# Attention, a soft mixture of experts and a gated layer on one core: the token softmax of the last tiles in two groups, the first tile in halves

**Profiler page.** One profiled execution on the slowest core, in us unless ns is written; L12 is line 12 of the kernel. 1 busy time (PEld: TensorE's weight loads), 2 busy tenths in 40 slices (PEclk: granted clock), 3 DMA queues, 4 the chain that ended last, 5 costly groups with the idle time before them and its releaser, 6 DMA issues.

```text
span 428.2 us, 9709 instructions
## 1 busy us (share of the span) xinstructions
PE 417.2 (97%) x3479; PEld 337.6 (79%) x3479; DVE 233.1 (54%) x695; ACT 214.9 (50%) x607; POOL 70.0 (16%) x112
## 2 busy tenths in 40 slices
PE   7899999999999999999999999999999999999996
PEld 6688888888888887544778888888888888888885
DVE  4558686677669755321675435444444444444532
ACT  3878776878777731002874343443434344343441
POOL 1233133222313310100792000000000000000000
PEclk9999999999999999999999999999999999999999
DMA  9957998898799479999900001010100001010101
GB/s 177 266 143 248 241 253 230 224 261 215 231 243 253 136 251 343 356 387 402 392 35 17 33 2 49 0 49 0 49 0 26 23 0 49 0 49 0 49 1 51
DMA packets 75556, 61.37 MB, mean 143 GB/s; under 512 B 57856, under 2 KB 57856, under 8 KB 75520
## 3 DMA queue, kind: packets, MB, share of 16 engines
q1 hardware_dynamic: 73440, 60.37, 46.8%
q10 hardware_dynamic: 2080, 0.52, 0.7%
HBM read 56.16 MB, written 4.72 MB: 142 GB/s over the span
## 4 chain that ended last, share of the span: by engine, by line
PE 87%; DVE 5%; ACT 4%; issue 2%; DMA 1%; POOL 0%; DVEq 0%; ACTq 0%
PE probs_turned L1094 23%; PE out_turned L1094 22%; PE scores L865 7%; PE probs_turned L874 4%; PE out_turned L890 4%; PE scores L1080 4%; PE routes L921 3%; PE scores L1017 3%; PE scores L1037 3%; PE out_turned L894 3%; ACT probs L442 2%; PE turns L905 2%; PE turns L848 2%; PE turns L838 2%; PE routes L945 1%
## 5 line engine op out<-in xcount | busy, mean ns | idle before, releaser
L781 DVE SCALAR_TENSOR_TENSOR g<-u,scores 128x512 f32<-128x512 f32 x71 | 48.8, 688 | 101.7 <-ACT u L490 101.6
L495 ACT ACTIVATE g_hi<-g 128x512 fp32r<-128x512 f32 x71 | 44.9, 633 | 114.8 <-PE out_turned L1094 114.4
L442 ACT ACTIVATE probs<-probs,rowmin 128x128 f32<-128x128 f32 (+1 forms) x160 | 62.0, 391 | 5.8 <-DVE rowmin L584 5.8
L1094 PE MATMUL probs_turned<-w_out_hi,g_hi 128*128 128x512 f32 x144 | 57.2, 397 | 0.5 <-DVE g_lo L787 0.4
L1094 PE MATMUL probs_turned<-w_out_hi,g_lo 128*128 128x512 f32 x144 | 56.1, 390 | 0.0
L1094 PE MATMUL out_turned<-w_out_hi,g_lo 128*128 128x512 f32 x144 | 56.1, 389 | 0.0
L1094 PE MATMUL out_turned<-w_out_hi,g_hi 128*128 128x512 f32 x144 | 56.0, 389 | 0.0
L787 DVE TENSOR_TENSOR g_lo<-g,g_hi 128x512 fp32r<-128x512 f32 x71 | 53.6, 755 | 3.8 <-ACT g_hi L495 3.8
L1094 PE MATMUL probs_turned<-w_out_lo,g_hi 128*128 128x512 f32 x144 | 55.5, 395 | 0.0
L1094 PE MATMUL out_turned<-w_out_lo,g_hi 128*128 128x512 f32 x144 | 54.7, 389 | 0.0
L490 ACT ACTIVATE u<-scores 128x512 f32<-128x512 f32 x71 | 41.3, 581 | 0.9 <-PE scores L1080 0.9
(11 more groups left out here) (152 smaller groups left out, 647.1 us busy)
## 6 DMA issues: line engine op xcount, KB each, us to landing
weight_ring<-in_moe_w_dram SPq DMA_DIRECT2D x30, 1024.0 KB, 7.5
out_dram<-y SPq DMA_DIRECT2D x18, 256.0 KB, 2.0
q_in<-in_q_dram SPq DMA_DIRECT2D x16, 256.0 KB, 4.6
v_in<-in_v_dram SPq DMA_DIRECT2D x16, 256.0 KB, 4.2
weight_ring<-in_moe_w_in_dram SPq DMA_DIRECT2D x8, 512.0 KB, 13.0
weight_ring<-in_moe_w_out_dram SPq DMA_DIRECT2D x8, 512.0 KB, 13.7
k_in<-in_k_dram SPq DMA_DIRECT2D x14, 256.0 KB, 4.6
weight_extra<-in_moe_w_dram SPq DMA_DIRECT2D x2, 1024.0 KB, 8.2
```

What stands on the lines that cost most here:

```text
L442: act.activation(probs[0:R, m % 2, h, :], probs[0:R, m % 2, h, :], ACT.Exp, bias=rowmin[0:R, m % 2, h:h + 1], scale=-1.0, accum_out=rsum[0 ...
L495: act.activation(g_hi[:, p % 2, :], g_sb[:, p % 4, :], ACT.Copy).then_inc(ghi_ready, 1)
L781: dve.scalar_tensor_tensor(out=g_sb[:, p % 4, :], in0=u_sb[:, p % 2, :], scalar=6.0, in1=bank[p % 4], op0=ALU.min, op1=ALU.mult).then_inc( ...
L1094: return pe.matmul(bank[4 + kk][:, :], g[:, p % 2, i * CHUNK + kk * P:i * CHUNK + (kk + 1) * P], w[:, c, :], start=(p == 0 and i == 0 and ...
```

**Old kernel.**

- median of 3 runs: 430.66 us (430.58 to 431.96)
- profiled execution, its own time: 429.92 us
- span of the profiled execution: 428.2 us
- granted clock, mean over the span: 1.000
- busy share PE, DVE, ACT, POOL: 97%, 54%, 50%, 16%
- attention up to its last product: 0 to 157.2 us
- from there to the first w1 product: 157.2 to 168.1 us

**Task.**

```python
# q, k, v: (4, 8, 576, 64); window 128, ALiBi bias
attn = softmax(mask(q @ k.T / 8 + bias))          # per batch and head
x = (attn @ v) as rows of 512                     # 2304 tokens x 512
logits = x @ phi                                  # 32 slots, 8 experts x 4
d = exp(logits - logits.max(0)); d /= d.sum(0) + 1e-9      # softmax over all tokens
slot_input = d.T @ x                              # 32 x 512
slot_out[e] = relu(slot_input[e] @ w1[e]) @ w2[e] # 512 -> 1024 -> 512
c = softmax(logits, axis=1)                       # softmax over the slots
y = c @ slot_out
h = y @ w_in;  out = (h * clip(h + 3, 0, 6) / 6) @ w_out   # 512 -> 2048 -> 512
```

**Change tried.**

1. **Softmax over tokens.** Batches 0 to 2 keep their steps, as groups 0 to 2. The last batch is split: group 3 is tiles 15 to 18, group 4 is tile 19. The running maximum is now kept by `keep_max`, one DVE operation of 128x128 after each tile's `route`, instead of `slot_part`. The maximum itself is the stationary operand of `spread_max`, so the diagonal matrix and two small operations go; `soften` does the exponentials ahead of the factor.
2. **Order at the end.** `turn_o(18)` and `route(18)` move ahead of `attend(38)`; DVE routes tiles 18 and 19 ahead of scaling them; group 3's steps run between those of tile 19. Group 3 and 4 have banks of their own. The last sum is of one tile. New fillers stand between the steps.
3. **Masked slots.** `x_held` is indexed so that tiles 15 to 19 take entries 0 to 4, and `slot_masked` lies on entries 5 and 6. POOL zeroes it once group 2 is summed and all logits are done.
4. **First tile.** q and k of tile 0 are loaded, turned and copied in halves of four heads; `scores(0)` needs only the first halves; DVE copies the first half of k. DVE's copy of tile 1's k moves from step 1, behind mask(1), to step 0, ahead of merge(1). SP issues one transfer more, ACT's queue one more.

```diff
+        def load_half_heads(eng, src, dst, first_landed, landed):
+            for i, done in enumerate((first_landed, landed)):
+                eng.dma_start(dst[:, 0, i * UH:(i + 1) * UH, :], src[0, i * UH:(i + 1) * UH, 0:P, :].rearrange(
+                    "h p d -> p h d")).then_inc(done, 16)
...
-                        sp.wait_ge(slots_summed, BATCHES)
+                        sp.wait_ge(slots_summed, GROUPS)
...
-            pool.wait_ge(slots_summed, BATCHES)
+            pool.wait_ge(slots_summed, BATCHES - 1)
+            pool.wait_ge(logit_done, NT)
             pool.memset(slot_m[:, :], 0.0).then_inc(late_zeroed, 1)
...
+            dve.wait_ge(k_half_turned, 1)
+            dve.tensor_copy(k_t[:, 0, 0:2, :], ps_b[:, 0:CHUNK].rearrange("p (a m) -> p a m", m=P))\
+               .then_inc(k_half_copied, 1)
...
+            def keep_max(n):
+
+                R = rows_of(n)
+                dve.wait_ge(logit_done, n + 1)
+                wait(dve, part_step, n)
+                dve.tensor_tensor(partmax[0:R, :, :], partmax[0:R, :, :], logits[0:R, n, :].unsqueeze(1)
+                                  .broadcast_to([R, QUADS, SLOTS]), ALU.max).then_inc(part_step, 1)
...
-                if m == 1:
+                if m == 0:
 
                     dve.wait_ge(k_turned, 2)
                     dve.tensor_copy(k_t[:, 1, :, :], k_bank(1)[:, :].rearrange("p (a m) -> p a m", m=P))\
...
+            invert(NT - 2)
+            route(NT - 2)
+            keep_max(NT - 2)
+            normalise(NT - 2)
+            invert(NT - 1)
+            slot_max(BATCHES - 1)
+            slot_shift(BATCHES - 1)
+            route(NT - 1)
+            keep_max(NT - 1)
+            normalise(NT - 1, 0, KC // 2)
+            slot_max(BATCHES)
+            normalise(NT - 1, KC // 2, KC // 2)
+            slot_shift(BATCHES)
+            slot_sum(BATCHES - 1)
+            slot_sum(BATCHES)
...
+            turn_half(q_in, ps_a, 0, q_half_in, q_half_turned)
+            turn_half(k_in, ps_b, 0, k_half_in, k_half_turned)
+            pe.wait_ge(q_half_copied, 1)
+            turn_half(q_in, ps_a, 1, q_ld[0], q_turned)
+            occupy(1, bank[5])
+            for m in range(UNITS + 1):
                 if m == 0:
                     scores(0)
+                    turn_half(k_in, ps_b, 1, k_ld[0], k_turned)
+                    occupy(2, bank[5])
                     scores(1)
-                    occupy(1, bank[5])
...
+                if m == UNITS:
+                    occupy(2, bank[3])
+                    turn_o(NT - 2)
+                    route(NT - 2)
                 if 2 <= m <= UNITS:
                     attend(m - 2)
...
+            attend(UNITS - 1)
+            turn_max(BATCHES - 1)
+            occupy(3, bank[3])
+            spread_max(BATCHES - 1)
+            route(NT - 1)
+            turn_o(NT - 1)
+            occupy(1, bank[3])
+            sum_slots(BATCHES - 1)
+            occupy(2, bank[3])
+            turn_max(BATCHES)
+            occupy(2, bank[4])
+            spread_max(BATCHES)
+            occupy(3, bank[4])
+            sum_slots(BATCHES)
```

More of the change, by code:

```diff
@@ L183, in k_bank, with held @@
             return ps_b if n < 2 else ps_a
+        def held(n):
+            return (n - (NT - TILES)) % XRING
         def rows_of(n):
@@ L656, in _, with slot_max @@
-            for m in range(LAST):
+            def keep_max(n):
[4 more added lines that the diff above has]
+                                  .broadcast_to([R, QUADS, SLOTS]), ALU.max).then_inc(part_step, 1)
+            def slot_max(g):
+                dve.wait_ge(cmax_turned, g + 1)
+                new, old = g % 2, 1 - g % 2
+                dve.tensor_reduce(gmax[:, 0, new:new + 1], max_bank(g)[:, 0:P], AX.X, ALU.max).then_inc(gmax_ready, 1)
+                dve.wait_ge(gmax_ready, g + 1)
+                wait(dve, acc_done, g - 1)
+                dve.tensor_tensor(gmax[:, 1, new:new + 1], gmax[:, 0, old:old + 1], gmax[:, 0, new:new + 1],
+                                  ALU.subtract)
@@ new lines, in slot_shift, with slot_sum @@
+            def slot_shift(g):
+                first, tiles = group(g)
+                dve.wait_ge(cmax_spread, g + 1)
+                wait(dve, slots_summed, min(g, BATCHES - 1))
+                dve.tensor_tensor(soft[:, soft_at(g), :], logits[:, first:first + tiles, :],
+                                  max_bank(g)[:, 0:SLOTS].unsqueeze(1).broadcast_to([P, tiles, SLOTS]),
+                                  ALU.subtract).then_inc(shifted, 1)
+            def slot_sum(g):
+                dve.wait_ge(slots_summed, g + 1)
+                dve.wait_ge(scaled, g + 1)
+                wait(dve, acc_done, g)
+                dve.scalar_tensor_tensor(out=acc[:, :], in0=acc[:, :], scalar=gmax[:, 1, g % 2:g % 2 + 1],
+                                         in1=sum_bank(g), op0=ALU.mult, op1=ALU.add).then_inc(acc_done, 1)
@@ L657, in _ @@
+            for m in range(UNITS):
                 if batch_at(m, GMAX_AT) is not None:
                     slot_max(batch_at(m, GMAX_AT))
-                if m < UNITS:
-                    merge(m)
-                    mask(m)
-                if m == 1:
+                merge(m)
+                mask(m)
+                if m == 0:
                     dve.wait_ge(k_turned, 2)
@@ L944, in sum_slots @@
+            def sum_slots(g):
+                first, tiles = group(g)
+                pe.wait_ge(softened, g + 1)
+                pe.wait_ge(normed, first + tiles + (g == BATCHES))
+                if g < BATCHES - 1:
+                    pe.wait_ge(logit_done, TILES * g + 7)
+                for n in range(first, first + tiles):
+                    t, R = n % TILES, rows_of(n)
                     for j in range(QUADS):
-                        ins = pe.matmul(ps_col[SLOTS * j:SLOTS * (j + 1), :], soft[0:R, t, :],
-                                        x_held[0:R, n % XRING, j, :], start=(t == 0), stop=(t == TILES - 1),
-                                        tile_position=(0, SLOTS * j))
+                        ins = pe.matmul(sum_bank(g)[SLOTS * j:SLOTS * (j + 1), :], soft[0:R, t, :],
+                                        x_held[0:R, held(n), j, :], start=(n == first),
+                                        stop=(n == first + tiles - 1), tile_position=(0, SLOTS * j))
```

208 lines of the change are left out of this document (93 added, 115 removed).

**Estimate beforehand.** PE, 97% busy, was taken as the bound, with gains only at attention's two ends. First tile -1.0, loop 0, end -2.3, loads +0.2 gave -3.1 us: 427.6 from the median 430.66, range 425.8 to 429.7.

**Outcome.** Change in run time: -1.0%.

The changed kernel takes 426.1 us (median of 7, 425.88 to 428.6) for 430.66 us before (7 runs, 430.49 to 431.96): ratio 0.9899, interval 0.9885 to 0.9914. That is 4.56 us less; forecast were 3.1 less, 427.6 us, in a range of 425.8 to 429.7. The profiled execution took 426.3 us with a span of 424.5, against 429.92 and 428.2. So the two traces account for 3.7 us, and 0.8 us of the difference of the medians is not in them (experiment 1).

A forecast was written before the change was run, and what follows sets the result against it.

The forecast's parts named there:

- The end of attention: From the last attends to w1: early tile 18 and a short last chain start w1 sooner, -2.3 us (-1.6 to -3.0).
- The first tile: Start of attention: halves of q and k and the moved copy let exps(1) start earlier, -1.0 us (-0.2 to -1.4).
- the loop: Attention's loop: keep_max's cost at uncovered merges and the return at batch ends cancel, 0 us (-0.8 to +1.2).
- wait for tile 1's k or tile 2's loads: Rival at the start: these loads come 0.5 us late and the first tile gives nothing; 428.6 us, chance 0.10.
- uncovered merges: Attention's loop: four merges without cover each pass on 0.15 to 0.27 us of keep_max, 0.7 us in all.
- The return at the batch ends: Last three uncovered merges: keep_max holds 0.34 us less than slot_part, PE sees at most 0.28; 0.8 us back over three.
- fourth uncovered merge, merge(6): Merge at 28.44 us, counted among four without cover: its exponentials end 0.06 us before PE turns them.
- POOL and keep_max: Rival in the loop: selects and keep_max lock each other out; 431.3 us or, behind both selects, 439.5; chance 0.08.
- cheap hop chain: End of attention: tile 19's spread to sums taken as 1.0 us, its sums as 0.4 us for 1.42.
- the fillers' cover: End of attention: if DVE is always ready first, new fillers cost 0.3 to 0.7 us each; included in the sum.
- Loads: Weights behind attention: loads come 0.9 us earlier, products 2.3, so +0.2 us is lost (0 to +1.3).
- the cap: Rival behind w1: the loads limit the end, then worth only 1.0 us; 428.7 us, chance 0.14.

The follow-up runs named there:

- experiment 1: Changed kernel with the first tile as before (whole loads, k of tile 1 copied in step 1): 428.18 us, ratio to before 0.9946.
- experiment 2: Changed kernel with only DVE's copy of tile 1's k moved back behind mask(1): 426.04 us, ratio to before 0.9896.
- experiment 4: Changed kernel with the keep_max of tiles 0 to 14 done twice: 428.23 us, ratio to before 0.9948.
- experiment 3: Changed kernel with slot_part in place of keep_max for the first three batches, slot_max still shorter: 427.03 us, ratio to before 0.9917.
- Experiment 9: Changed kernel with turn_o(18) and route(18) behind the last attend again, split kept: 429.03 us, ratio to before 0.9959.
- experiment 5: Changed kernel with the last batch as one group of five tiles again, fillers fitted to it: 426.00 us, ratio to before 0.9899.
- experiment 6: Changed kernel with POOL's zeroing of slot_masked behind the last sums again: 426.30 us, ratio to before 0.9894.
- experiments 7: Changed kernel with sixteen of the eighteen fillers at the end of attention left out: 428.20 us, ratio to before 0.9924.
- Experiment 10: Changed kernel with seven of the eighteen fillers at the end left out: 426.17 us, ratio to before 0.9891.

**Why the prediction was right, point by point.**

The time, 426.1, lies in the stated range (425.8 to 429.7), near its lower edge, and 0.1 under the range that the prediction gave its own forecast (426.2 to 428.9). The end of attention came out as argued. The first tile gave less than forecast and the loop more, for reasons that the prediction did not have; that these errors cancel in part is luck.

**First tile: the mechanism was right in its first half, wrong in its second.** The halves land ahead of the filler's end and merge(0) comes 1.1 us earlier (forecast 1.3). The prediction said that merge(1) would not keep this and that exps(1) would gain because "DVE has no copy behind mask(1) any more, so scores(2) can start when tile 1's q is copied (10.0) and not at 12.06". This step failed: scores(2) have 0.8 us of slack, and the moved copy only delays merge(1) and with it exps(1), by 0.36 us (experiment 2). The gain is what the halves bring less this. It is 0.7 us against the profiled execution and at an equal clock, some 1.3 against an execution whose clock rises as late as in experiment 1. No wait for tile 1's k or tile 2's loads appeared, so that rival is out.

**Loop: the term was mis-sized.** Cost, where and how often were right: 0.29 us an operation, three uncovered merges at 0.27 (forecast four, 0.7 in all), dose and place confirmed by experiment 4. The return at the batch ends was the error: capped at the 0.28 us that PE was seen to wait there, times three, 0.8, it was 0.42 each, 1.26 in all. That makes -0.44 for the term's 0; the other 0.39 of the measured 0.83 is the stall in the trace of before. Which hop carries each 0.42 was not taken apart further than "slot_part" (experiment 3). The forecast's fourth uncovered merge, merge(6), does pay (0.33 us) when the old first tile is back, and its cover in the changed kernel comes from merge(5), which DVE no longer starts half a microsecond late (experiment 1): the prediction had no such term, and the returns at the batch ends are there with either first tile.

**POOL and keep_max.** All 20 keep_max of the changed kernel took 0.28 or 0.29 us: that rival is out. The reading that POOL is idle for at least 0.59 us behind the logits was off at three of the 17 places (0.47 to 0.49 us), still enough for 0.29. The rule of the Trainium skill (SBUF — State Buffer, "SBUF: two separate sides") that the rival came from was hardly put to the test. One keep_max, at 153.26, met a select of POOL, which began 0.06 us later and took 0.50 us where the others of its shape took 0.41 or 0.42; that is less than the 0.23 us that keep_max still had to run, and POOL's times are rough. But DVE is held by POOL in this kernel, at another operation, the first of `invert`, 128x8:

```profile
83.52 0.63 POOL L417 TENSOR_SCALAR_AFFINE_SELECT pt_diag<-pt_diag 128x512 f32<-128x512 f32 x1 [3.04 <-ACT pt_diag L466]
83.65 0.53 DVE L639 TENSOR_SCALAR rinv<-rsum 128x8 f32<-128x8 f32 x1
```

With POOL idle a tile's takes 0.15 or 0.16 us. In the changed kernel 19 of the 20 begin while a select runs, and each of these ends 0.02 or 0.03 us behind that select, after 0.18 to 0.54 us. PE shows no idle time that it could account for.

**End of attention: right, and the order did it.** -2.22 for -2.3. Experiment 9 gives the order of tile 18 2.1 to 2.8 us where the clock holds, experiment 5 the split 0.17, experiment 6 the early zeroing 0.12. The prediction's working had carried the split as a cheap hop chain against 1.42 us of sums; it is nearly a wash, because the group of four keeps PE for 1.02 us and needs its own turn, spread and fillers ahead of the second maximum. What the prediction said of the fillers' cover, that without it they cost 0.3 to 0.7 each, left out their use: experiments 7 and 9 show the clock at half in this stretch when they are gone or when PE has less around them.

**Loads: right in place, right in size at first, then given back.** Forecast: loads 0.9 us earlier, products 2.3, 0.2 lost. Seen: 0.35 us of waiting at w2's last half piece. From w1 to the end it is 0.03. In the chain of before PE goes through ACT's and DVE's work at 217.7 to 222.7 us of the first chunk, and in that of the changed kernel it does not; that this is where the 0.3 went is read from the two chains and was not tested. Experiment 10 shows the cap: 0.84 us more at the end becomes 0.65 us more of waiting.

**The 1.5 us between 3.1 and 4.56:** 0.8 is the loop as traced and 0.8 what the medians differ by beyond the traces; the first tile's -0.7 for -1.0, the end's -2.22 for -2.3 and the loads' +0.03 for +0.2 take 0.2 back. Of the trace of before two things stand against each other: its start was 0.7 us quicker than experiment 1's, its stall made it 0.39 us slower than without. If the stall is rare, about 0.4 of the 4.56 stays unexplained; if most executions of before have it and their clock rises as late as in experiment 1, nearly nothing does. One trace of before can't settle that. The prediction had noted that this execution was 0.74 us under the median, and then applied the difference worked out on it to the median as it was.

**What to carry to other kernels.**

When an operation in a loop is replaced, look for the iterations whose chain goes through the engine that executes it. Merges with cover ignored even a doubled operation, and six of fifteen paid for it in full. At a seam between two phases, the order of what is already possible (a tile turned 2.3 us earlier, counted from merge(39), under other products) was worth several times the finer splitting of what has to come last. And fillers between dependent hops are part of the path's speed: take out those that are measurably late, not all, and look at the clock after it. Before a loop's gain is put down to an edit, look at several traces for a late start of one instruction that no wait explains.

**What the runs showed that was not expected.**

- Without fillers the granted clock was 0.50 in the windows from 160 to 171 us, and 0.61 and 0.70 in experiment 9, with single executions of one kernel from 425.93 to 430.91 us. With eleven of eighteen fillers left it stayed at 1.000 in all four timed executions.
- The first merge came between 6.56 and 7.52 us after the start, over ten runs with this first tile, mostly by when PE's products went from 0.21 to 0.11 us apart (5.5 to 7.7 us), while the loop repeated to 0.02 us where nothing in it was changed, but for the stall below. One profiled execution was 0.1 to 1.2 us quicker than all 31 timed ones of its kernel.
- DVE started merge(5) 0.45 us later behind its scores in both traces with the old first tile than in the twelve others, with no other wait in the profile.
- An operation of DVE of 0.15 us took up to 0.54 us while POOL's select ran, and ended 0.02 or 0.03 us behind it each time.
- A stall of PE of 0.4 us with no wait in the profile, at the same attend, in 2 of 14 traces (once before, once with fewer fillers; merge(17) to merge(19) 9.06 and 9.12 us for 8.67).
- Filling one gap in the transfer queue (222 to 386 GB/s) opened another 12 us later (386 to 310 GB/s), and the last load came later, not earlier.
